# Half-height transposes into paired PSUM banks, four shared pairs and new stage orders in a chunked recurrence

**Profile.** One profiled execution on the slowest core, in us unless ns is written; L12 is line 12 of the kernel. 1 busy time (PEld: TensorE's weight loads), 2 busy tenths in 40 slices (PEclk: granted clock), 3 DMA queues, 4 the chain that ended last, 5 costly groups with the idle time before them and its releaser, 6 DMA issues.

```text
span 1034.5 us, 29780 instructions
## 1 busy us (share of the span) xinstructions
PE 953.1 (92%) x12330; PEld 803.8 (78%) x12330; DVE 512.3 (50%) x705; ACT 390.0 (38%) x719; POOL 450.6 (44%) x629
## 2 busy tenths in 40 slices
PE   5647999999988888998999999999999999999998
PEld 4536878888876677776888888888888888888887
DVE  7896776677643542895243324332433243234321
ACT  2114555555554554563233323331333133324321
POOL 4585595959587960332133123321332233123311
PEclk9886999999998999999999999999999999999999
DMA  6764667675645541561000100010001000100000
GB/s 103 117 115 69 137 104 146 104 142 100 135 85 114 113 83 29 170 182 39 1 27 1 31 1 26 0 30 0 25 0 30 0 25 0 30 0 26 1 0 26
DMA packets 242915, 61.27 MB, mean 59 GB/s; under 512 B 223728, under 2 KB 238832, under 8 KB 242800
## 3 DMA queue, kind: packets, MB, share of 16 engines
q1 hardware_dynamic: 147760, 44.86, 19.5%
q10 hardware_dynamic: 95040, 14.76, 8.8%
HBM read 44.89 MB, written 14.68 MB: 58 GB/s over the span
## 4 chain that ended last, share of the span: by engine, by line
PE 60%; SPq 17%; DVE 6%; issue 6%; POOL 4%; DMA 3%; ACT 2%; ACTq 2%; DVEq 0%; POOLq 0%
PE ring L1225 22%; PE acc L1225 17%; PE ring L1235 8%; SPq L266 8%; PE acc L1291 4%; PE ring L1267 3%; SPq L349 3%; SPq L304 2%; SPq L363 2%; POOL sysX L455 2%; ACTq L269 2%; POOL prod L451 1%; PE single L488 1%; PE pair L685 1%; DVE xsum L934 1%
## 5 line engine op out<-in xcount | busy, mean ns | idle before, releaser
L1413 POOL TENSOR_TENSOR hid_lo<-sq,hid_hi 128x512 fp32r<-128x512 f32 x132 | 173.9, 1318 | 444.3 <-ACT hid_hi L1352 444.3
L451 POOL TENSOR_TENSOR prod<-sysX 128x220 f32<-128x220 f32 (+14 forms) x191 | 98.2, 514 | 70.2 <-DMA sysX<-systems 51.1
L1464 DVE TENSOR_SCALAR clip<-ring 128x512 f32<-128x512 f32 x96 | 66.1, 689 | 116.8 <-PE ring L1235 113.9
L455 POOL TENSOR_TENSOR sysX<-sysX,prod 128x220 f32<-128x220 f32 (+14 forms) x191 | 111.9, 586 | 15.0
L1352 ACT CAST hid_hi<-sq 128x512 fp32r<-128x512 f32 x132 | 82.0, 621 | 95.4 <-DVE sq L1470 73.6
L1376 ACT ACTIVATE sq<-clip 128x512 f32<-128x512 f32 x96 | 60.7, 632 | 131.5 <-DVE clip L1464 129.7
L1470 DVE SCALAR_TENSOR_TENSOR sq<-clip,sq 128x512 f32<-128x512 f32 x96 | 70.7, 736 | 60.1 <-ACT sq L1376 60.1
L1495 DVE TENSOR_TENSOR sq<-ring,clip 128x512 f32<-128x512 f32 x36 | 24.9, 692 | 120.3 <-PE ring L1235 98.0
L1225 PE MATMUL acc<-hid_hi,wout_hi 128*128 128x512 f32 x192 | 75.9, 395 | 4.8 <-POOL hid_lo L1413 4.5
L1398 ACT COPY clip<-ring 128x512 f32<-128x512 f32 x36 | 21.2, 589 | 153.6 <-PE ring L1235 153.6
L1225 PE MATMUL ring<-x_hi,win_hi 128*128 128x512 f32 x192 | 75.0, 390 | 0.8 <-DVE settled L1567 0.8
(11 more groups left out here) (167 smaller groups left out, 2162.1 us busy)
## 6 DMA issues: line engine op xcount, KB each, us to landing
nat_r<-in_r_dram SPq DMA_DIRECT2D x96, 40.0 KB, 2.9
nat_k<-in_k_dram ACTq DMA_DIRECT2D x48, 80.0 KB, 3.1
vz<-in_v_dram SPq DMA_DIRECT2D x96, 40.0 KB
xT<-yT SPq DMA_DIRECT2D x96, 40.0 KB
out_dram<-res SPq DMA_DIRECT2D x24, 160.0 KB, 1.8
inverses_T<-sysX SPq DMA_DIRECT2D x7, 512.0 KB, 4.2
nat_w<-in_w_dram ACTq DMA_DIRECT2D x44, 80.0 KB
nat_a<-in_a_dram ACTq DMA_DIRECT2D x44, 80.0 KB, 3.3
```

Of the source, the lines that this page charges most:

```text
L451: g_.tensor_tensor(some, X[:, 0:j, j:j + 1].to_broadcast([P, j, rest]), X[:, j:j + 1, j + 1:BLK].to_broadcast([P, j, rest]), ALU.mult)\
L455: g_.tensor_tensor(X[:, 0:j, j + 1:BLK], X[:, 0:j, j + 1:BLK], some, ALU.add)\
L1413: nc.gpsimd.tensor_tensor(hid[at % HB][1][:, :], sq[at % 2][:, :], f32(hid[at % HB][0][:, :]), ALU.subtract)\
L1464: nc.vector.tensor_scalar(clip[f % 2][:, :], ring[(f + 2) % 4][:, :], -1.0, None, ALU.max).then_inc(clipped, 1)
```

**Timings so far.**

| | value |
|---|---|
| time before, median of 3 runs | 1035.83 us (1035.09 to 1040.76) |
| span of the profiled execution | 1034.5 us |
| PE busy | 953.1 us (92%) |
| PE weight load busy | 803.8 us (78%) |
| DVE busy | 512.3 us (50%) |
| ACT busy | 390.0 us (38%) |
| POOL busy | 450.6 us (44%) |
| chain that ended last, PE | 60% |
| chain that ended last, SP's queue | 17% |

**Computes.**

```python
B, H, S, D = 4, 8, 768, 40
for t in range(S):
    y[:, :, t] = einsum('bhd,bhde->bhe', r_t, state)
    Sa = einsum('bhde,bhe->bhd', state, a_t)
    state = state * w_t[:, :, None, :] - einsum('bhd,bhe->bhde', Sa, b_t) + einsum('bhd,bhe->bhde', v_t, k_t)
x = y.transpose(0, 2, 1, 3).reshape(3072, 320)
h = x @ w_in                       # 320 x 2048
g = where(h >= 1, h, where(h <= -1, 0, (h + 1) ** 2 / 4))
x = g @ w_out                      # 2048 x 320
h = maximum(maximum(x @ w1, x @ w2), x @ w3)   # 320 x 768
out = h @ w_out2                   # 768 x 320
```

**Change tried.** All transposes that took 128 rows at once are written as two of 64 rows, one into each bank of a pair (`k` already was). The readers take the new layout; their element counts stay. The two single banks become a fourth pair, and `w`, `st` and `b` move to other pairs. All stage lists are in a new order; no operation changes its engine. The core of the diff:

```diff
-        pair = [... f"pair{i}", [P, 2, 512] ... for i in range(3)]
-        single = [... f"single{i}", [P, 1, 512] ... for i in range(2)]
+        pair = [... f"pair{i}", [P, 2, 512] ... for i in range(4)]
...
-            "PE": [("g", 0), ("p", 0), ("gs", 0), ("qt", 0), ("a", 9), ("w", 11), ("z", 0), ("dn", 10), ("ys", 0),
-                   ("k", 1), ("vz", 0), ("yt", 0), ("n", 9), ("st", -1), ("rr", 0), ("r", 2), ("b", 10), ("ak", 1),
-                   ("xy", 0)],
+            "PE": [("g", 0), ("p", 0), ("gs", 0), ("qt", 0), ("a", 9), ("w", 11), ("z", 0), ("dn", 10), ("k", 1),
+                   ("vz", 0), ("ys", 0), ("n", 9), ("yt", 0), ("rr", 0), ("st", -1), ("ak", 1), ("r", 2), ("xy", 0),
+                   ("b", 10)],
...
-            "SP": [("load v1", 1), ("load v0", 1), ("system", 8), ("load r0", 2), ("solved", 1), ("load r1", 2),
-                   ("dense", -1), ("unit", 8), ("y", -1), ("inverse", 1)],
+            "SP": [("load r1", 2), ("load v1", 1), ("load r0", 2), ("dense", -1), ("system", 8), ("solved", 1),
+                   ("unit", 8), ("load v0", 2), ("inverse", 1), ("y", -1)],
...
-        SOLVE_FROM, SOLVE_AT = [3, 3, 5, 5, 5, 5, 8], 8
+        SOLVE_FROM, SOLVE_AT = [3, 7, 5, 5, 5, 5, 7], 11
...
-        BANK = {"g": 2, "p": 3, "qt": 3, "a": 1, "w": 4, "z": 0, "dn": 3, "ys": 1, "k": 2, "vz": 0, "n": 2, "st": 4,
-                "rr": 0, "r": 3, "b": 4, "ak": 2}
+        BANK = {"g": 2, "p": 3, "qt": 3, "a": 1, "w": 2, "z": 0, "dn": 3, "ys": 1, "k": 2, "vz": 0, "n": 2, "st": 3,
+                "rr": 0, "r": 3, "b": 0, "ak": 2}
...
-            return ps[:, 0, :].rearrange("r (p j t) -> r p j t", p=HP, j=2)
+            return ps[:, :, 0:HP * CH].rearrange("r j (p t) -> r p j t", p=HP)
...
             def transposed(n, g, x):
                 ps = begin(n, g)
                 for p in range(HP):
-                    last = nc.tensor.transpose(ps[:, 0, p * P:(p + 1) * P], x[:, p, :, :].rearrange("t s e -> t (s e)"),
-                                               ident[:, :])
+                    for j in range(2):
+                        last = nc.tensor.transpose(ps[:, j, p * CH:(p + 1) * CH],
+                                                   x[rows(j), p, :, :].rearrange("t s e -> t (s e)"),
+                                                   ident[rows(j), rows(j)])
...
-                    last = nc.tensor.transpose(ps[:, j, m * P:(m + 1) * P], src.rearrange("t i e -> t (i e)"),
-                                               ident[:, :])
+                        at = (j * HP + m) * CH
+                        for half in range(2):
+                            src = vz[g % NATS["v"]][rows(half), 0, j, s, 2 * q:2 * q + 2, :]
+                            last = nc.tensor.transpose(ps[:, half, at:at + CH], src.rearrange("t i e -> t (i e)"),
+                                                       ident[rows(half), rows(half)])
...
-                    nc.tensor.transpose(ps[:, 0, p * P:(p + 1) * P], rates[g % RATED][:, at:at + P], ident[:, :])
-                    last = nc.tensor.transpose(ps[rows(0), 0, p * P:(p + 1) * P], decay(g)[:, p, 0, 1:CH + 1],
-                                               ident[:, :])
+                    for s in range(2):
+                        nc.tensor.transpose(ps[:, s, p * CH:(p + 1) * CH], rates[g % RATED][rows(s), at:at + P],
+                                            ident[rows(s), rows(s)])
+                    for s in range(2):
+                        last = nc.tensor.transpose(ps[rows(0), s, p * CH:(p + 1) * CH],
+                                                   decay(g)[rows(s), p, 0, 1:CH + 1], ident[rows(s), rows(s)])
```

More of the change, by code:

```diff
@@ L51, in sem @@
             return signals.enter_context(nc.semaphore(name))
-        pair = [ctx.enter_context(nc.psum_tensor(f"pair{i}", [P, 2, 512], F32)) for i in range(3)]
-        single = [ctx.enter_context(nc.psum_tensor(f"single{i}", [P, 1, 512], F32)) for i in range(2)]
+        pair = [ctx.enter_context(nc.psum_tensor(f"pair{i}", [P, 2, 512], F32)) for i in range(4)]
         def ring(name, n, shape, dt=F32):
@@ L106, in attention @@
         ORDER = {
-            "PE": [("g", 0), ("p", 0), ("gs", 0), ("qt", 0), ("a", 9), ("w", 11), ("z", 0), ("dn", 10), ("ys", 0),
-                   ("k", 1), ("vz", 0), ("yt", 0), ("n", 9), ("st", -1), ("rr", 0), ("r", 2), ("b", 10), ("ak", 1),
-                   ("xy", 0)],
-            "ACT": [("load a0", 9), ("load w0", 11), ("rates", 2), ("load k0", 2), ("load b1", 10), ("r", 1),
[4 rows of a table removed]
-            "POOL": [("kn", 1), ("step", 0), ("step", 0), ("step", 0), ("stTc", -1), ("step", 0), ("total", -1),
-                     ("step", 0), ("step", 0), ("step", 0), ("step", 0), ("step", 0)],
@@ L117, in attention @@
-            "SP": [("load v1", 1), ("load v0", 1), ("system", 8), ("load r0", 2), ("solved", 1), ("load r1", 2),
-                   ("dense", -1), ("unit", 8), ("y", -1), ("inverse", 1)],
+            "PE": [("g", 0), ("p", 0), ("gs", 0), ("qt", 0), ("a", 9), ("w", 11), ("z", 0), ("dn", 10), ("k", 1),
+                   ("vz", 0), ("ys", 0), ("n", 9), ("yt", 0), ("rr", 0), ("st", -1), ("ak", 1), ("r", 2), ("xy", 0),
+                   ("b", 10)],
+            "ACT": [("dense", -1), ("load k1", 2), ("r", 1), ("load a0", 9), ("rates", 2), ("load a1", 10), ("b", 9),
[4 rows of a table added]
@@ L119, in attention @@
+            "POOL": [("kn", 1), ("step", 0), ("step", 0), ("step", 0), ("total", -1), ("step", 0), ("step", 0),
+                     ("stTc", -1), ("step", 0), ("step", 0), ("step", 0), ("step", 0)],
+            "SP": [("load r1", 2), ("load v1", 1), ("load r0", 2), ("dense", -1), ("system", 8), ("solved", 1),
+                   ("unit", 8), ("load v0", 2), ("inverse", 1), ("y", -1)],
         }
         FINISH = {
[8 rows of a table removed]
-            "POOL": [("step", 0), ("step", 0), ("step", 0), ("step", 0), ("step", 0), ("step", 0), ("kn", 2),
-                     ("stTc", 10), ("step", 0), ("total", -1), ("step", 0), ("step", 0), ("step", 0), ("step", 0)],
@@ L131, in attention @@
-            "SP": [("load r0", 5), ("load r1", 4), ("solved", 4), ("unit", 13), ("load v0", 3), ("dense", 2),
-                   ("system", 5), ("load v1", 9), ("inverse", 8), ("y", 11)],
[8 rows of a table added]
+            "POOL": [("step", 0), ("step", 0), ("kn", 5), ("step", 0), ("step", 0), ("stTc", 17), ("step", 0),
+                     ("total", -1), ("step", 0), ("step", 0), ("step", 0), ("step", 0), ("step", 0), ("step", 0)],
+            "SP": [("load r1", 7), ("unit", 3), ("load r0", 4), ("solved", 7), ("dense", 3), ("load v0", 21),
+                   ("load v1", 7), ("inverse", 2), ("y", 27), ("system", -16)],
@@ L133, in attention @@
         }
         START = {
[L135 to L138, removed]
[4 rows of a table added]
             "POOL": [("step", 0), ("step", 0), ("step", 0), ("step", 0), ("step", 0), ("step", 0), ("step", 0),
@@ L140, in attention @@
                      ("step", 0)],
-            "SP": [("unit", 12), ("load r0", 13), ("load r1", 11), ("system", 11)],
+            "SP": [("load r1", 0), ("unit", 12), ("load r0", 16), ("system", 11)],
         }
@@ L149, in attention @@
         READERS = {"xy": ("x", "y")}
-        BANK = {"g": 2, "p": 3, "qt": 3, "a": 1, "w": 4, "z": 0, "dn": 3, "ys": 1, "k": 2, "vz": 0, "n": 2, "st": 4,
-                "rr": 0, "r": 3, "b": 4, "ak": 2}
-        bank_of = {n: (pair + single)[at] for n, at in BANK.items()}
+        BANK = {"g": 2, "p": 3, "qt": 3, "a": 1, "w": 2, "z": 0, "dn": 3, "ys": 1, "k": 2, "vz": 0, "n": 2, "st": 3,
+                "rr": 0, "r": 3, "b": 0, "ak": 2}
+        bank_of = {n: pair[at] for n, at in BANK.items()}
         OUTS = {"qt": 2, "z": 2}
@@ L169, in attention @@
         totalled, flag_step = sem("totalled"), sem("flag_step")
-        CONSTS, MASKED, PADDED = 4, 4, 2 + NATS["w"] + NATS["a"] + len(pair + single)
+        CONSTS, MASKED, PADDED = 4, 4, 2 + NATS["w"] + NATS["a"] + len(pair)
         CLEARED = EARLY + LATE + NATS["r"] + NATS["v"] + 1
@@ L521, in vz_ @@
                         s, q = divmod(m, 2)
-                        src = vz[g % NATS["v"]][:, 0, j, s, 2 * q:2 * q + 2, :]
-                        last = nc.tensor.transpose(ps[:, j, m * P:(m + 1) * P], src.rearrange("t i e -> t (i e)"),
-                                                   ident[:, :])
+                        at = (j * HP + m) * CH
[3 more added lines that the diff above has]
+                                                       ident[rows(half), rows(half)])
                 last.then_inc(done["vz"], 1)
@@ L638, in st_ @@
                     for q in range(HP // 2):
[L639 to L642, removed]
+                        at = (2 * j + q) * CH
+                        for s in range(2):
+                            src = stT[g % 2][rows(s), j, 2 * q:2 * q + 2, :]
```

(15 more changed lines are left out.)

**After the run.** The kernel now needs 1.9% more time.

The changed kernel takes 1057.89 us (median of 4 runs, 1053.52 to 1059.60); the kernel before, run beside it, 1038.30 us (4 runs, 1035.09 to 1040.81). The ratio is 1.0191, with a 95% interval of 1.0147 to 1.0235: the change makes the kernel slower by about 19.6 us.

What follows compares the result with a forecast made beforehand. It took steady groups as held by TensorE and SyncE's issues, close together. Of 24 us saved on TensorE, 4 to 5 us in steady stages, 4 in the last and up to 2 in the opening sum to 10.5: 1025 us, range 1008 to 1041.

Steps and rivals of the forecast that it cites:

- The sum: Whole kernel: 10.5 us saved, from steady groups, opening and last stages, giving 1025 us.
- One full transpose costs 0.12 to 0.13 us and two halves 0.10: TensorE in the recurrence: transposes written as halves save 1.0 us per group, 24 us over 24 groups.
- SyncE's queue, full at 13.80 us a group: Stages still issuing `system`, about 15: SyncE issues as many transfers, so a group shrinks only 0.3 us, 4 to 5 us.
- The rest of the sum: Beyond TensorE's saving: 0.3 us in about 15 stages, 4 us in the last eight, up to 2 us from the opening.
- the last stages: Last eight stages, with fewer SyncE issues: 0.5 us a group saved, 4 us.
- the opening: Start of the recurrence, with fewer SyncE issues: as much as another 2 us saved.
- a loop of the state: Opening and last eight stages: the serial state loop holds the pace and has 0.24 us less in `vz`.
- The other side: PSUM, five places become four: `w`, `st`, `b` wait, 0.4 us in 20 stages, 8 us more, 1044; slower overall: 0.18.

**Why the prediction was wrong.**

It forecast 1025 us, about 11 us less than before, and the kernel became 19.6 us slower. Step by step:

- **The sum holds only what the half transposes save; apart from shared PSUM places nothing costs.** This is the step that failed. The sum took the new stage lists as neutral, without a reason. The main cause of the measured outcome is one entry in them: ScalarE issues the load of the second half of the input w behind a copy (`p`) of the very stage in which TensorE transposes it, 1.6 to 2.4 us before TensorE is free for it, and the load takes 3.1 us to land. TensorE stood 16.7 us for it from 104 to 286 us, and its clock fell to 1.2 GHz during or just behind six of these ten waits. Moved late alone in the kernel before, this entry cost 18.6 us (1038.19 to 1056.78 us); moved early alone in the changed kernel, it gave 10.8 of the 19.6 us back (1057.89 to 1047.06 us). So it is the largest part of the loss and not all of it. Both could be read beforehand: the entry's new neighbours in the diff, and in the trace before the landing times of the equally large loads of a, b and k, 2.9 to 3.5 us in the median.
- **One full transpose costs 0.12 to 0.13 us and two halves 0.10, 1.0 us a group saved.** Right in kind, too small in size: at full clock 16 halves took 0.61 us and the saving is 1.6 us a group. The term was sized by the eight halves of `k`, which stood at 0.39 us.
- **SyncE's queue, full at 13.80 us a group, keeps most of that saving from the end.** That the saving is kept from the end came true, more strongly than it was put. With the half transposes, the old lists and the transposes of `b` moved behind `xy`, the last matmuls of the group, TensorE was busy 14.7 us less from 104 to 286 us, the groups kept 14.15 us each, SyncE's queue stood 1.6 us in that stretch, and the time was 1037.09 us against 1038.09. That SyncE's queue is what held the pace is not shown. It was as good as full, but GpSimd's solving was busy 132 of the 182 us and makes up 29% of the chain that ended last in that stretch, against 5% for the two SyncE lines that the view names; before, four SyncE lines made up 62%. Taking issues away was not tried.
- **The rest of the sum, 0.3 us less for each of 15 groups, 4 us in the last stages and 2 in the opening.** In that same kernel the first state sum, which ends a group, came 3.6 us earlier (99.88 against 103.47 us), the next eleven groups kept the old pace, and the ten after those took 5.3 us longer (141.5 against 136.2 us by the state sums), at a mean granted clock of 0.90 against 0.95. So the opening gave what was put down for it and more, and the last stages gave it back. They were put down as held by a loop of the state from each group to the next; by the code that loop runs from a group to the one after the next, since even and odd groups hold different batches. In the changed kernel the opening ended 2.3 us earlier.
- **The other side: four places for PSUM instead of five, `w`, `st` and `b` wait for other operations' readers, 1044 us.** With the new layout and the old lists the kernel took 1045.39 us, so the mechanism is real. In part the figure came out by luck. From 104 to 286 us `b` stood 12.6 us until `rr` had been read out and `st` 1.2 us until `dn` had, `w` stood for none, and `k`, which had not been named, stood 5.1 us for the reader of `w`. A group there took 14.97 us against 14.15, twice the 0.4 us put down, but the opening ended 2.1 us earlier. The changed kernel is slower for another reason; its new lists avoid the wait of `b`, and `b` moved alone gave 8.3 us.

What is left open: with the w load early, the changed kernel is still about 9 us slower than before. In its trace TensorE waits 12.6 us at the transposes `vz` from 104 to 286 us, its clock there is 0.92 and a group takes 14.93 us against 14.15, though that execution as a whole took 1038.12 us; that this wait is the cause is not shown, as `ys` put ahead of `vz` left it at 11.1 us and the time at 1046.88 us. The opening order, the solving times and the finish of the new lists were not tried apart. With the full transposes and the places of before, the new lists cost 14.5 us more than the late load alone (1071.30 against 1056.78 us), so some other part of them costs as well.

**What to carry to other kernels.**

A diff that says "new order" is to be costed like new code: for each load in an in-order engine's list, take the time from its issue to the first instruction that needs it, and compare it with the landing time in the trace. Here 1.6 to 2.4 us stood against 3.1, and one entry was worth 18.6 us in one kernel and 10.8 in the other. And where a second engine or queue is as full as the one that gets less to do, the saved work can become idle time: 14.7 us less work on TensorE left the groups at 14.15 us each.

The Trainium skill, in "DMA: Bandwidth & Descriptors", section "Anatomy of one DMA — SWDGE (gpsimd) path", notes that "any semaphore wait happens on the issuing sequencer before dispatch". The section is on transfers that GpSimd issues; the trace shows the same for ScalarE's queue: the load behind the `p` copy was issued at 227.92 us, when that copy, which had waited for TensorE, started at 227.91. A place in a list thus sets an issue time by whatever the entries ahead of it wait for.

**What the runs showed of the hardware that was not expected.**

- Sixteen 64-row transposes into alternating banks took 0.61 us in a full queue, 38 ns each, where eight 128-row ones took 1.02 us. Halving the height made the same job 40% cheaper, not equal. In groups of eight the halves took 0.39 us, 49 ns each.
- The loss of a wait is more than the wait. The same 32 matmuls took 0.69 us at 2.4 GHz and 1.13 us at 1.2 GHz, and around one wait of 3.76 us the clock was low for 6.8 us (232.3 to 239.1).
- A low clock need not show in the time where TensorE is not the limit: in the opening of the changed kernel it was at 1.2 GHz from 20.7 to 95.7 us, and the first state sum still came 2.3 us earlier than before. With the same half transposes and the old lists at full clock it came 2.1 us earlier, so no cost of the low clock shows there, though the order of the work was another.
